# Moving the last store of the attention rows into the block of routing and experts

## The edit

The two buffers `x_pair` are now allocated outside of the attention, on the right side of SBUF, next to the tables and the logits, so that they outlive the first block. The last pair's four transfers are no longer issued by SyncE at the end of the first block: `attention` returns a function that issues them, and SyncE calls it at the start of its part of `experts`. The other 15 pairs are stored as before. The wait for `normed` in front of the last pair's transfers is gone, since the end of the block stands between.

```diff
 def attention(...):
-    x_pair = [sb(f"x_pair{n}", [P, NT, 2, PART]) for n in range(2)]
...
+    def store_rows(sp, i):
+        b, c = divmod(i, PPB)
+        rows = x_dram[1 + SEQ * b:1 + SEQ * (b + 1), :]
+        for h in range(2):
+            cols = slice(P * c + HD * h, P * c + HD * (h + 1))
+            sp.dma_start(rows[0:FULL, cols].rearrange("(t p) d -> p t d", p=P), x_pair[i % 2][:, 0:END, h, 0:HD]).then_inc(x_out[i % 2], 16)
+            sp.dma_start(rows[FULL:SEQ, cols], x_pair[i % 2][0:LAST, END, h, 0:HD]).then_inc(x_out[i % 2], 16)
...
             def store(i):
                 sp.wait_ge(normed, NT * (i + 1))
-                (the same four transfers)
+                store_rows(sp, i)
...
                 if i:
                     store(i - 1)
-            store(PAIRS - 1)
             sp.wait_ge(table_in, 16)
...
+    return lambda sp: store_rows(sp, PAIRS - 1)
 def experts(...):
     @block.sync
     def _(sp):
...
+        store_last(sp)
         for i in range(LAST_TILE + 1):
             if i == LAST_TILE - 1:
                 sp.wait_ge(hand.v_clear, 1)
...
 def build(...):
+            x_pair = [early.enter_context(nc.sbuf_tensor(f"x_pair{n}", [P, NT, 2, PART], FP, side="right")) for n in range(2)]
             with ExitStack() as own:
-                attention(..., weights, x_out, u_in)
+                store_last = attention(..., weights, x_pair, x_out, u_in)
```

More of the change, by code:

```diff
@@ L98, in nth, with attention @@
     return (2 * NT - 1) * i + 2 * t + h + 1
-def attention(nc, ctx, q, k, v, s, U, w_gates, w1, w2, cum_dram, x_dram, logits, ident, tables_in, table, weights, x_out, u_in):
+def attention(nc, ctx, q, k, v, s, U, w_gates, w1, w2, cum_dram, x_dram, logits, ident, tables_in, table, weights, x_pair, x_out, u_in):
     def sb(name, shape, dt=FP):
@@ L903, in __init__, with experts @@
         self.ys_stores = [len(range(n, MAX_TILES, 2)) for n in range(2)]
-def experts(nc, block, ctx, own, hand, weights, probabilities, idx, prob_slot, tile_rank1, rank_tiles, routed, x_out, u_in, w1, w2, x_dram, ys_dram,
+def experts(nc, block, ctx, own, hand, weights, probabilities, idx, prob_slot, tile_rank1, rank_tiles, routed, x_out, store_last, u_in, w1, w2, x_dram, ys_dram,
             V, w_ch1, w_ch2, ident):
@@ L1597, in build @@
             consts = {name: table[0:rows, start:start + n] for name, (rows, start, n) in where.items()}
+            x_pair = [early.enter_context(nc.sbuf_tensor(f"x_pair{n}", [P, NT, 2, PART], FP, side="right")) for n in range(2)]
             with ExitStack() as own:
-                attention(nc, own, q, k, v, s, U, w_gates, w1, w2, cum_dram, x_dram, logits, ident[:, :], tables_in, table, weights, x_out, u_in)
+                store_last = attention(nc, own, q, k, v, s, U, w_gates, w1, w2, cum_dram, x_dram, logits, ident[:, :], tables_in, table, weights, x_pair, x_out, u_in)
             with nc.Block() as block:
@@ L1606, in build @@
                     late.enter_context(nc.sbuf_tensor("both_halves", [P, 2 * 4 * WC], FR, side="right"))
-                    experts(nc, block, ctx, late, hand, weights, probabilities, idx, prob_slot, tile_rank1, rank_tiles, routed, x_out, u_in, w1, w2, x_dram, ys_dram,
+                    experts(nc, block, ctx, late, hand, weights, probabilities, idx, prob_slot, tile_rank1, rank_tiles, routed, x_out, store_last, u_in, w1, w2, x_dram, ys_dram,
                             V, w_ch1, w_ch2, ident[:, :])
```

## What the kernel has to compute

```python
def reference(**kwargs):
    attn_out = _attn_ref(q, k, v, s)                       # 4 batches, 8 heads, 576 tokens, 64 wide
    x = attn_out.transpose(0, 2, 1, 3).reshape(B, S, H * D)  # (4, 576, 512)
    x = _moe_ref(x, w_gate, w_local, w1, w2)               # 8 experts, 512 -> 1024 -> 512
    return _moe2_ref(x, U, V, w_ch1, w_ch2)

def _attn_ref(q, k, v, s):
    ...
    scores = scale * q @ k.T                               # per batch and head, causal
    cum = np.cumsum(np.maximum(s, 0.0), axis=-1)
    scores = np.where(causal, -1e9, scores + np.minimum(-(cum[:, None] - cum[None, :]), 0.0))
    return softmax(scores) @ v

def _moe_ref(x, w_gate, w_local, w1, w2):
    logits = x @ w_gate
    local_gate = 1 / (1 + np.exp(-(x @ w_local)))
    # a token's expert e: argmax of its logits when it is the first or local_gate < 0.5,
    # otherwise the expert of the token before it
    out[b, s] = p[e] * (np.maximum(x[b, s] @ w1[e], 0.0) @ w2[e])     # p: softmax of the logits

def _moe2_ref(x, U, V, w_ch1, w_ch2):
    u = x + (x.transpose(0, 2, 1) @ U @ V).transpose(0, 2, 1)
    return u + np.maximum(u @ w_ch1, 0.0) @ w_ch2
```

## The kernel as it stood

| | before |
|---|---|
| median of 3 runs (lowest to highest) | 1011.76 us (1010.41 to 1013.35) |
| the profiled execution, its time / its span | 1011.43 us / 1009.6 us |
| TensorE matmul busy | 986.5 us (98%) |
| VectorE / ScalarE / GpSimd busy | 423.0 / 297.2 / 365.5 us |
| granted TensorE clock, mean over the span | 0.993 |

### Its profile

One profiled execution on the slowest core, in us unless ns is written; L12 is line 12 of the kernel. 1 busy time (PEld: TensorE's weight loads), 2 busy tenths in 40 slices (PEclk: granted clock), 3 DMA queues, 4 the chain that ended last, 5 costly groups with the idle time before them and its releaser, 6 DMA issues.

```text
span 1009.6 us, 16113 instructions
## 1 busy us (share of the span) xinstructions
PE 986.5 (98%) x5719; PEld 794.2 (79%) x5719; DVE 423.0 (42%) x1015; ACT 297.2 (29%) x694; POOL 365.5 (36%) x514
## 2 busy tenths in 40 slices
PE   5999999989999999999999989999999999999998
PEld 3777777777878777777787779888888888888887
DVE  5777777756444444444444445321122112122111
ACT  3777777751203331223100036311101111111010
POOL 4887777713777774557200034210010001000000
PEclk9999999998999999999999999999999999999999
DMA  7787666413485554446102361010020002001001
GB/s 169 178 221 183 165 145 174 114 39 96 155 276 162 173 185 130 128 136 180 63 21 96 113 214 38 12 53 0 1 84 1 1 1 84 1 1 43 0 1 43
DMA packets 119393, 97.84 MB, mean 97 GB/s; under 512 B 83762, under 2 KB 86195, under 8 KB 119316
## 3 DMA queue, kind: packets, MB, share of 16 engines
q1 hardware_dynamic: 99604, 54.45, 19.4%
q10 hardware_dynamic: 16272, 29.43, 9.7%
q0 software_dynamic: 3440, 12.91, 4.2%
HBM read 79.52 MB, written 17.54 MB: 96 GB/s over the span
## 4 chain that ended last, share of the span: by engine, by line
PE 75%; DVE 1%; DMA 1%; issue 0%; ACT 0%; POOLq 0%
PE ps_hm L1496 19%; PE ps_ym L1512 15%; PE ps_h L1158 14%; PE ps_y L1168 13%; PE ps_z L1512 4%; PE ps_t L1210 2%; PE ps_z L1200 2%; PE ps_x L1131 1%; PE ps_ut L1482 1%; PE ps_prob L833 1%; PE ps_x L1168 1%; PE ps_prob L827 0%; DMA x<-ys_dram,slot_flat 0%; PE ps_u L1473 0%; PE ps_tok L855 0%; DVE x L1378 0%
## 5 line engine op out<-in xcount | busy, mean ns | idle before, releaser
L967 POOL TENSOR_TENSOR weights<-xw_raw,weights 128x512 fp32r<-128x512 f32 x112 | 143.4, 1291 | 68.6 <-ACT weights L1028 67.5
L1396 DVE SCALAR_TENSOR_TENSOR hT_lo<-ps_hm,hT_hi 128x512 fp32r<-128x512 f32 (+1 forms) x80 | 51.0, 638 | 250.4 <-ACT hT_hi L1451 250.4
L1451 ACT ACTIVATE hT_hi<-ps_hm 128x512 fp32r<-128x512 f32 (+1 forms) x80 | 44.4, 555 | 295.4 <-PE ps_hm L1496 295.3
L1028 ACT CAST weights<-xw_raw 128x512 fp32r<-128x512 f32 x112 | 68.9, 620 | 190.3 <-DMA xw_raw<-in_w 112.8
L1168 PE MATMUL ps_y<-weights,hidT_hi 128*128 (+1 forms) x384 | 123.0, 402 | 0.0
L1317 POOL DMA_INDIRECT x<-ys_dram,slot_flat x18 | 17.1, 950 | 289.5 <-DMA out_y<-x 182.7
L1496 PE MATMUL ps_hm<-uT_hi,wa_hi 128*128 128x512 f32 (+1 forms) x320 | 119.5, 373 | 0.4 <-DVE wa_lo L1353 0.4
L1496 PE MATMUL ps_hm<-uT_hi,wa_lo 128*128 128x512 f32 (+1 forms) x320 | 117.9, 368 | 0.0
L1496 PE MATMUL ps_hm<-uT_lo,wa_hi 128*128 128x512 f32 (+1 forms) x320 | 117.8, 368 | 0.0
L1158 PE MATMUL ps_h<-weights,xT_hi 128*128 (+1 forms) x400 | 113.3, 425 | 0.9 <-DVE xT_hi L1076 0.9
L1158 PEld LDWEIGHTS ps_h<-weights,xT_hi 128*128 128x128 f32 x400 | 73.6, 189 | 26.3 <-issue 12.0
(11 more groups left out here) (213 smaller groups left out, 1648.0 us busy)
## 6 DMA issues: line engine op xcount, KB each, us to landing
xw_raw<-in_w ACTq DMA_DIRECT2D x112, 256.0 KB, 2.8
cum_bc<-cum_dram SPq DMA_DIRECT2D x32, 288.0 KB, 3.8
ys_dram<-ys SPq DMA_DIRECT2D x25, 256.0 KB, 3.1
out_y<-x SPq DMA_DIRECT2D x18, 256.0 KB, 2.1
q_raw<-in_q SPq DMA_DIRECT2D x32, 128.0 KB, 2.5
k_raw<-in_k SPq DMA_DIRECT2D x32, 128.0 KB, 2.6
v_raw<-in_v SPq DMA_DIRECT2D x32, 128.0 KB, 3.4
pre_raw<-in_w SPq DMA_DIRECT2D x16, 256.0 KB, 3.9
```

Source lines behind the costliest of these rows:

```text
L967: nc.gpsimd.tensor_tensor(piece(rank, p, 1), w_raw[(k - 1) % RAW], piece(rank, p, 0), ALU.subtract).then_inc(raw_used, 1)
L1028: nc.scalar.copy(piece(rank, p, 0), w_raw[k % RAW]).then_inc(w_rounded, 1)
L1396: nc.vector.scalar_tensor_tensor(hT_lo[g % RING][:, 0:w], ps_h[g % 2][:, 0:w], 0.0, hT_hi[g % RING][:, 0:w], ALU.max, ALU.subtract).then_i ...
L1451: nc.scalar.activation(hT_hi[g % RING][:, 0:w], ps_h[g % 2][:, 0:w], ACT.Relu).then_inc(h_hi_done, 1)
```

## Timing with the edit

Change in run time: -0.24%.

| | before | after |
|---|---|---|
| median, 20 executions each (lowest to highest) | 1012.66 us (1010.27 to 1014.43) | 1010.09 us (1008.27 to 1012.49) |
| ratio, 95% interval | | 0.9976 (0.9969 to 0.9983) |
| the profiled execution, its time / its span | 1011.43 / 1009.6 us | 1008.27 / 1006.5 us |
| granted TensorE clock, mean over the span | 0.993 | 0.998 |

In this comparison the changed kernel is 0.24% faster. A second one, 12 executions beside 23 of the kernel before, gave 0.9985 (0.9975 to 0.9995), that is 0.15%. The profiled execution of the changed kernel is the fastest of its 20, so the two profiles differ by more than the medians do.

The account below looks back on a forecast made before the run. The end of the first block was taken to bound the kernel, with the chain of waits then running through the routing and TensorE. Sum: 1011.76 - 1.2 (earlier start) - 0.2 (clock) = 1010.3 us, range 1008.3 to 1012.0.

Parts of the forecast that it names:

- the arrival of SyncE at the end of the first block: First block's end: SyncE's drain, last at 224.9 us because it issues four stores, holds up the routing; without them TensorE's is last.
- The earlier start: Second block: starts 1.4 us earlier, perhaps 1.2 with semaphores allowed for; the gain should reach the kernel's end.
- The allowance: Between first and second block: handing around the semaphores lowers the earlier start from 1.4 to perhaps 1.2 us.
- The added work: New block's start: four stores take about 2.1 us of issue, ScalarE's first weight loads start about 1 us later; off the path.
- The clock term: TensorE's clock after its idle stretch, which shrinks from 1.94 to about 0.6 us: uncertain gain, counted as 0.2 us.
- two stretches at half clock: After TensorE's idle and around 242 us: about 0.6 us saved if the first goes, up to 2 more if the second does.
- The way to a slower kernel: First expert products: half clock lasts into them, 24 matmuls take about 9.4 instead of 5.8 us; 1013.5 us with some idle time.

## Afterwards

### Why the prediction was right

**The main cause is the arrival of SyncE at the end of the first block, and it is shown.** All engines meet there, and the chain that sets the end of the kernel begins behind it. Before, SyncE issued the last pair's four transfers for 2.1 us and its drain ended at 224.9 us, 1.4 us behind TensorE's (223.5). With the transfers moved into the next block TensorE is last, and the routing starts 1.98 instead of 3.33 us after the last write of `x_pair`. Compared at equal granted clock, the changed kernel is 1.46 +- 0.24 us faster. With four more such transfers at the block's end the routing starts 2.38 us later, and the kernel is 2.12 +- 0.22 us slower at equal clock, 0.36% (3.6 us) slower in all. With `x_pair` moved in SBUF but the store left where it was, nothing changes (ratio 0.9994, 0.9982 to 1.0006).

**The earlier start was forecast at 1.4 us, 1.2 after an allowance for the semaphores, and measured 1.35.** The ends of three drains in the trace were enough. The allowance was not needed: the semaphores are handed around after the last drain in both kernels, 0.2 to 0.3 us each time. The Trainium skill ("PSUM — Partial Sum Buffer", section "Engine vs sequencer instructions") says that a drain waits for the engine to go fully idle. The trace agrees for TensorE, whose drain lasted 2.2 us and ended with its last filling matmuls, at 223.5 us. It also shows what a drain of SyncE leaves out: the last store was issued at 223.95 us, the fastest of the 64 such stores landed 1.7 us after its issue, and the drain was over at 224.9. What SyncE cost at this block's end was the issuing of its transfers and not their landing.

**The added work was said to be off the path, and is.** ScalarE's first weight loads, which wait for the stores, were forecast 1 us later. They stand at 228.30 us instead of 227.52, but the attention had ended 1.07 us later in that execution: from the last write of `x_pair` they start after 5.37 us instead of 5.66, a little earlier than before. The size of that step was wrong, and nothing hung on it. GpSimd takes up the weights 4.36 us behind the row numbers in both kernels (at 245.07 and 246.31 us).

**The clock term was right in what a profile shows, and its size on average is small and not settled.** The prediction named two stretches at half clock, counted only 0.2 us, and gave 0.6 us if the first went and up to 2 more if the second did; the profiles differ there by 0.91 and 1.50. In every one of the eight profiled executions the first fall goes with TensorE's idle stretch ahead of the routing: with 1.67 us or more of idle the clock fell to 0.50 soon behind it (with 4.31 us already inside it), and the way to the expert numbers took 6.05 us or more; with 0.60 us or less it stayed at 1.00 and the way took 5.14 us. The second stretch at 1.2 GHz was shortened with it but did not go: the 18 matmuls there that only keep TensorE busy took 5.7 to 6.0 us instead of 6.9 to 7.0. Together that is 2.4 us in a profile. But the kernel before, with only the idle stretch filled up, showed all of it in its profile and was no faster in time: 0.9998 (0.9987 to 1.0008) and 0.9995 (0.9983 to 1.0007). The falls also come and go in one and the same kernel. 11 of 35 executions of the unchanged kernel had a mean clock of 0.998, the value of the three profiled executions that had nothing but the shortened second fall. The unchanged kernel's own profile, at 0.993, had both falls and a third at 595 to 600 us (clock 0.66), a stretch that the change does not touch; the changed kernel had none there in its first profile (1.00) and one in its second (0.75). So a kernel that differs by nothing spreads over 4 to 5 us with its clock, at 0.66 to 0.71 us for each 0.001 of mean clock. The Trainium skill ("TensorE: Matmul & The Clock Gate", "Part 1: The HAM clock gate (the "warmup" mystery)") says that the number of matmuls at the lower clock at a kernel's start varies from run to run of the same kernel. No run here shows that for the start, where the clock was 1.00 in all eight profiles; what varies here lies in mid-kernel.

The clocks of all executions say how much is left for the idle stretch. The changed kernel was at 0.998 in 9 of 32 executions and the unchanged one in 16 of 58, the same share. In the kernel before with only the idle stretch filled up the mean clock was higher by 0.0006 +- 0.0005 and 0.0009 +- 0.0005, which is an estimated 0.4 and 0.7 us from the 0.66 and 0.71 us above; in the changed kernel's second comparison it was higher by 0.0003 +- 0.0005, an estimated 0.2 us. That a long idle stretch does cost clock is clear in the other direction: with four more transfers, and 4.31 us of idle, it was lower by 0.0027 +- 0.0006, an estimated 1.8 us.

**The way to a slower kernel did not come.** It was that the half clock would last into the first expert products, for 1013.5 us in all; its own terms, 3.6 us on top of 1010.3, would give 1013.9. In the changed kernel the clock was back at 1.00 from 244 us on, before the first of them at 247.3.

**The total.** The forecast was a gain of 1.4 us, 1010.3 us in all (its terms give 1010.36); the medians give 2.6 us and 1010.1 in the first comparison, and 1.7 us in the second. 1.35 us of this is the start. That the total came within 0.2 us is luck: the forecast stood on the median of 3 executions, 1011.76 us, where 20 gave 1012.66, and this 0.9 us and the gain that the forecast lacked cancelled. What the first comparison has beyond the start, about 1.1 us, is not explained: the runs do not settle whether the clock gave it or chance did. Mean clocks in the two comparisons were 0.9967 and 0.9962 for the changed kernel, and 0.9964 and 0.9959 for two groups of the kernel before; for the kernel before in the first comparison none is on record.

### To carry to other kernels

Where engines meet at the end of a block, list when each one's drain ends: the gap between the last and the last but one is what moving work of the last across the boundary can bring, and here it came out to within 0.1 us. Where the issuing engine is the last to arrive, transfers that nobody needs for a while are better issued behind such a meeting than ahead of it, if their source can live that long. When an effect is a few tenths of a per cent, compare executions at equal granted clock, and do not add up what two single profiles differ by.

### What the runs showed of the hardware

- Changing nothing but the filling matmuls ahead of a block's end (8 to 14) took away one stretch at half clock and shortened another, 15 us later, in both profiles, by 2.46 and 2.49 us together against the profile before. Over 12 and 11 executions the time did not change measurably (0.9998 and 0.9995).
- An idle stretch of 1.67 to 1.94 us was followed by a fall of the clock that began when TensorE had work again: in the kernel before TensorE idled from 223.5 to 225.4 us, the clock was 1.00 until 226.75 and 0.50 from 227.0 on. An idle stretch of 4.31 us had the fall inside it: TensorE idled from 223.5 to 227.84 us, and the clock was 1.00 until 227.0 and 0.50 from 227.25 on.
- SyncE's drain at a block's end did not wait for its stores to land: it was over 0.4 us after the issue of the last one had ended. From the last engine's drain to the next block's first instruction it took 0.2 to 0.3 us.
- The span's part ahead of the last write of `x_pair` differed between profiled executions of the same kernel by 1.2 us (222.02 and 223.24 us for the filled kernel), as much as the whole effect of the change.
